# Expert 0's late tile with its tokens stationary, its early places filled from four chunks, and expert 1's entries and first weights loaded sooner

### What does this kernel compute?

```python
# attention: pooled attention (means of 4 positions) + a local one (|i - j| < 4)
x = attention(q, k, v)                       # 2304 tokens x 512
x = ((x @ w1) * (x @ w2)) @ w3 @ w_out       # 512 -> 1024 -> 1024 -> 512
logits = x @ w_gate                          # 2304 x 8
expert_idx = np.argmax(logits, axis=1)
gate_w = softmax(logits)[np.arange(N), expert_idx]
for e in range(8):
    mask = expert_idx == e
    h = np.maximum(x[mask] @ w1[e], 0.0)     # 512 -> 1024
    out[mask] = gate_w[mask, None] * (h @ w2[e])   # 1024 -> 512
```

### What was edited?

- The early places of expert 0 are filled from the first four chunks instead of five. The count so far (`seen_sum(32, ...)`) and `bump` move into the product of the last chunk, the early gather comes ahead of the listing of chunk 5, and the early rows are transposed during the second of the last three output tiles of the gated product.
- The logits, gates and entries of the last chunk are computed earlier among expert 0's hidden tiles: the transposes and the logits of its last tile stand inside hidden tiles 0 and 1, and DVE does all of the entries ahead of the low parts of hidden tiles 2 to 7.
- Expert 0's late tile: instead of 8 hidden tiles with w1 stationary and 128 tokens moving (96 matmuls of 128 columns), the tokens are stationary and w1 moves, 512 columns at a time (24 matmuls), ReLU goes into `x2_sb`, and eight transposes put the hidden rows back into columns.
- The late tile's entries have a tensor of their own (`entry_l`), so that expert 1's entries load into `entry_g` without waiting for the late gather; expert 1's w1 is loaded as soon as expert 0's w1 has been split.

```diff
@@ -196,6 +196,7 @@
     entry_g = small("entry_g", [P, M3, 2], I32)
+    entry_l = small("entry_l", [P, 2], I32)
     entry_y = small("entry_y", [P, M3, 2], I32)
@@ -291,6 +292,8 @@
         s_h, s_hhi, s_hfree = sem("s_h"), sem("s_hhi"), sem("s_hfree")
+        s_el = sem("s_el")
+        s_rows, s_relu = sem("s_rows"), sem("s_relu")
         s_y, s_yfree = sem("s_y"), sem("s_yfree")
@@ -301,7 +304,7 @@
-        SEEN_AT = (NC_ - 1) * (M3 * E_ + 15)
+        SEEN_AT = (NC_ - 2) * (M3 * E_ + 15)
@@ -429,8 +432,8 @@
-            def store_x2(c):
-                for m in range(M3):
+            def store_x2(c, tiles=range(M3)):
+                for m in tiles:
                     sp.wait_ge(s_x2free, c * M3 + m + M3 + 1)
@@ -447,24 +450,26 @@
-            def load_first(m0, m1):
-                for dst, done in ((entry_g, s_eg), (entry_y, s_ey)):
-                    sp.dma_start(dst[:, m0:m1], lists[m0 * P:m1 * P, :].rearrange("(m p) c -> p m c", p=P)
-                                 ).then_inc(done, 16)
+            def load_first(dst, done, m0, m1):
+                sp.dma_start(dst, lists[m0 * P:m1 * P, :].rearrange("(m p) c -> p m c", p=P)).then_inc(done, 16)
...
             sp.wait_ge(s_x, NC_ * KD)
+            sp.wait_ge(s_listed, 16 * (NC_ - 2) * M3)
+            load_first(entry_g[:, 0:EARLY_M], s_eg, 0, EARLY_M)
+            load_first(entry_y[:, 0:EARLY_M], s_ey, 0, EARLY_M)
             load_e1(0)
             load_e2(0)
-            sp.wait_ge(s_listed, 16 * (NC_ - 1) * M3)
-            load_first(0, EARLY_M)
-            store_x2(NC_ - 1)
+            store_x2(NC_ - 1, (0,))
+            sp.wait_ge(s_e1, KD)
+            load_e1(1)
+            store_x2(NC_ - 1, range(1, M3))
             sp.wait_ge(s_listed, 16 * NC_ * M3)
-            load_first(EARLY_M, M3)
-            for m in range(M3):
+            load_first(entry_l[:].unsqueeze(1), s_el, EARLY_M, M3)
+            for m in range(EARLY_M):
                 sp.wait_ge(s_xg[m], 16)
             load_entries(1, entry_g, s_eg)
-            sp.wait_ge(s_e1, KD)
-            load_e1(1)
+            load_first(entry_y[:, EARLY_M:M3], s_ey, EARLY_M, M3)
+            sp.wait_ge(s_xg[EARLY_M], 16)
             sp.wait_ge(s_e2, KFF)
@@ -608,7 +613,7 @@
             nc.gpsimd.sem_inc(s_entryfree, 1)
-            with po.Fori(0, NC_ - 1) as c:
+            with po.Fori(0, NC_ - 2) as c:
                 list_chunk(c)
@@ -618,21 +623,24 @@
             for m in range(M3):
-                po.wait_ge(s_stored[m], 16 * (NC_ - 1) + 16)
+                po.wait_ge(s_stored[m], 16 * (NC_ - 2) + 16)
+            po.wait_ge(s_x, NC_ * KD)
             for m in range(EARLY_M):
...
                 nc.gpsimd.indirect_dma_start(
-                    out=xg[m][:], out_offset=None, in_=x2_d[0:N - C, :],
+                    out=xg[m][:], out_offset=None, in_=x2_d[0:N - 2 * C, :],
                     in_offset=bass.IndirectOffsetOnAxis(ap=entry_g[:, m, 0:1], axis=0),
-                    bounds_check=N - C - 1, oob_is_err=False).then_inc(s_xg[m], 16)
-            list_chunk(NC_ - 1)
+                    bounds_check=N - 2 * C - 1, oob_is_err=False).then_inc(s_xg[m], 16)
+            for c in range(NC_ - 2, NC_):
+                list_chunk(c)
             for m in range(M3):
                 po.wait_ge(s_stored[m], 16 * NC_ + 16)
-            po.wait_ge(s_eg, 32)
-            for m in range(EARLY_M, M3):
-                gather(m)
+            po.wait_ge(s_el, 16)
+            nc.gpsimd.indirect_dma_start(
+                out=xg[EARLY_M][:], out_offset=None,
+                in_=x2_d, in_offset=bass.IndirectOffsetOnAxis(ap=entry_l[:, 0:1], axis=0)).then_inc(s_xg[EARLY_M], 16)
@@ -642,7 +650,7 @@
             def next_gather(e):
-                po.wait_ge(s_eg, e * 16 + 32)
+                po.wait_ge(s_eg, e * 16 + 16)
                 for m in range(M3):
@@ -822,9 +830,13 @@
-            def products(c):
+            def products(c, last=False):
...
                 for f in range(KF):
+                    if last and f == 2:
+                        pe.wait_ge(s_entry, c - 1)
+                        pe.wait_ge(s_route, SEEN_AT)
+                        seen_sum(32, s_sofar, ())
                     pe.wait_ge(s_abfree, c * KF + f + 1)
@@ -918,9 +930,11 @@
-            def hidden_tile(turn, f, c0, width):
+            def hidden_tile(turn, f, c0, width, between=None):
                 pe.wait_ge(s_hfree, turn * KFF + f + 1)
                 for k in range(KD):
+                    if between and k == KD // 2:
+                        between()
                     for n, (s, r) in enumerate(PARTS):
@@ -937,36 +951,31 @@
             LAST = NC_ - 1
-            products(LAST)
+            products(LAST, last=True)
             for m in range(M3):
...
                 x2_tile(f, 0)
-            pe.wait_ge(s_entry, LAST)
-            pe.wait_ge(s_route, SEEN_AT)
-            seen_sum(32, s_sofar, ())
+            pe.wait_ge(s_abfree, NC_ * KF + 2)
             for f in range(KF):
                 x2_tile(f, 1)
-            pe.wait_ge(s_abfree, NC_ * KF + 2)
+                if f == 1:
+                    to_columns(0, range(EARLY_M))
+            pe.wait_ge(s_wg, 32)
             for f in range(KF):
                 x2_tile(f, 2)
-                if f == 3:
+                if f == 2:
                     x2_columns(0, 1)
-                if f == 5:
-                    to_columns(0, range(EARLY_M))
-            pe.wait_ge(s_wg, 32)
-            x2_logits(0, 1)
+                if f == 6:
+                    x2_logits(0, 1)
             pe.wait_ge(s_e1, KD)
...
             for f in range(KFF):
-                hidden_tile(0, f, 0, EARLY)
-                if f == 0:
-                    x2_columns(1, 2)
-                if f == 1:
-                    x2_logits(1, 2)
-                if f == 3:
+
+                hidden_tile(0, f, 0, EARLY, between=((lambda: x2_columns(1, 2)), (lambda: x2_logits(1, 2)))[f] if f < 2 else None)
+                if f == 2:
                     ranks(LAST)
@@ -980,10 +989,23 @@
             pe.wait_ge(s_tlo, M3)
-            for f in range(KFF):
-                hidden_tile(1, f, EARLY, LATE)
-            to_columns(1)
+            for j in range(FF // D):
+                pe.wait_ge(s_hfree, KFF + 1 + j)
+                for k in range(KD):
+                    for n, (s, r) in enumerate(PARTS):
+                        mm = nc.tensor.matmul(ps[:, j, :], x_s[:, s, k, EARLY:C],
+                                              w_s[:, r, k * FF + D * j:k * FF + D * (j + 1)],
+                                              start=(k == 0 and n == 0), stop=(k == KD - 1 and n == 2))
+                mm.then_inc(s_rows, 1)
+            to_columns(1, range(2))
+            for j in range(FF // D):
+                pe.wait_ge(s_relu, j + 1)
+                for q in range(D // P):
+                    tr = nc.tensor.transpose(ps[:, j, P * q:P * (q + 1)], x2_sb[j][:, P * q:P * (q + 1)], ident[:])
+                tr.then_inc(s_h, D // P)
+            to_columns(1, range(2, M3))
             for f in range(KFF):
@@ -1255,24 +1277,29 @@
             copy_x2(LAST, 0)
+            tokens_hi(0, range(EARLY_M))
             copy_x2(LAST, 1)
             x2_columns(0)
-            tokens_hi(0, range(EARLY_M))
             copy_x2(LAST, 2)
+            x2_columns(1)
             for f in range(KFF):
                 hidden_hi(0, f, 0, EARLY)
+                e2_hi(0, f)
                 if f == 0:
-                    x2_columns(1)
-                e2_hi(0, f)
-                if f == 2:
                     gate_exp(LAST)
...
                 result(0, m)
-            for f in range(KFF):
-                hidden_hi(1, f, EARLY, LATE)
-            tokens_hi(1)
+            for j in range(FF // D):
+                act.wait_ge(s_rows, j + 1)
+                scaled(x2_sb[j][:], ps[:, j, :], ACT.Relu).then_inc(s_relu, 1)
+            tokens_hi(1, range(2))
+            for j in range(FF // D):
+                act.wait_ge(s_h, KFF + D // P * (j + 1))
+                copy(h_s[:, HI, D // P * j:D // P * (j + 1), EARLY:C], ps[:, j, :].rearrange("p (f t) -> p f t", t=P)
+                     ).then_inc(s_hhi, D // P)
+            tokens_hi(1, range(2, M3))
             e1_hi(1)
@@ -1548,6 +1575,7 @@
             LAST = NC_ - 1
+            assert chain.turn * chain.per + chain.before + chain.steps == SEEN_AT
             PER_F = M3 * E_ // (KF - 2)
@@ -1558,12 +1586,16 @@
                     chain.link(logit(m, e))
+                if f == 3:
+                    dve.wait_ge(s_sofar, 1)
+                    chain.link(ts(bump[:], ps[:, 7, 32:33], -1.0, float(EARLY), ALU.mult, ALU.add))
+                    chain.link(ts(bump[:], bump[:], 0.0, None, ALU.max))
+                    chain.link(tt(list_at[:, 0:1], list_at[:, 0:1], bump[:], ALU.add))
                 if f == KF - 2:
...
             entries(LAST - 1)
```

(35 more changed lines are left out.)

### Where does the old version spend its time?

One profiled execution on the slowest core, in us unless ns is written; L12 is line 12 of the kernel. 1 busy time (PEld: TensorE's weight loads), 2 busy tenths in 40 slices (PEclk: granted clock), 3 DMA queues, 4 the chain that ended last, 5 costly groups with the idle time before them and its releaser, 6 DMA issues.

```text
span 713.5 us, 16243 instructions
## 1 busy us (share of the span) xinstructions
PE 686.0 (96%) x6093; PEld 615.8 (86%) x6094; DVE 399.2 (56%) x952; ACT 271.0 (38%) x600; POOL 168.0 (24%) x181
## 2 busy tenths in 40 slices
PE   5999999899999999999999999789999999999996
PEld 4777777799899899898998997769889989889894
DVE  6667766742157367367376487332646657365370
ACT  5556655542212122122122223323536556355341
POOL 3787776230000100100100003121411311302011
PEclk9999999899999999999999999899999999999999
DMA  9888776800310200300200800108465576465311
GB/s 283 230 233 235 224 196 173 219 12 0 120 45 1 32 13 0 44 0 0 44 0 0 259 22 30 46 15 281 128 225 195 159 258 208 157 236 189 120 41 38
DMA packets 46489, 84.00 MB, mean 118 GB/s; under 512 B 10830, under 2 KB 21072, under 8 KB 46320
## 3 DMA queue, kind: packets, MB, share of 16 engines
q1 hardware_dynamic: 41952, 72.26, 33.8%
q0 software_dynamic: 4496, 11.18, 5.0%
HBM read 73.83 MB, written 11.18 MB: 119 GB/s over the span
## 4 chain that ended last, share of the span: by engine, by line
PE 90%; DMA 3%; DVE 3%; issue 2%; POOL 1%; ACT 1%; DVEq 0%; POOLq 0%
PE ps L820 28%; PE ps L925 16%; PE ps L933 14%; PE ps L858 12%; PE ps L696 7%; PE ps L759 3%; PE ps L721 2%; PE ps L738 2%; PE ps L742 2%; PE ps L771 2%; PE ps L711 1%; PE ps L917 1%; DMA expert_lists<-entry,slot 1%; DMA xg<-x_rows,entry_g 1%; DMA entry_g<-expert_lists 1%
## 5 line engine op out<-in xcount | busy, mean ns | idle before, releaser
L820 PE MATMUL ps<-x_s,w_s 128*128 128x384 f32 x1152 | 202.2, 335 | 0.0
L820 PEld LDWEIGHTS ps<-x_s,w_s 128*128 128x128 f32 x1152 | 200.3, 188 | 0.6 <-issue 0.2
L925 PE MATMUL ps<-x_s,w_s 128*128 128x256 f32 (+3 forms) x864 | 120.8, 300 | 2.0 <-DVE w_s L1313 1.1
L925 PEld LDWEIGHTS ps<-x_s,w_s 128*128 128x128 f32 x864 | 119.4, 190 | 3.2 <-issue 1.5
L933 PE MATMUL ps<-w_s,h_s 128*128 128x512 f32 x504 | 118.0, 394 | 0.0
L933 PEld LDWEIGHTS ps<-w_s,h_s 128*128 128x128 f32 x504 | 94.7, 190 | 19.4
L858 PE MATMUL ps<-w3o_s,h_s 128*128 128x512 f32 x432 | 102.1, 395 | 0.0
L858 PEld LDWEIGHTS ps<-w3o_s,h_s 128*128 128x128 f32 x432 | 81.2, 190 | 16.4
L1466 DVE CUSTOM_DVE_ANT_0 junk<-x_sb,wg 128x512 f32<-128x512 f32 x128 | 88.3, 690 | 4.1 <-DVE logits L1466 1.3
L604 POOL DMA_INDIRECT expert_lists<-entry,slot x18 | 20.6, 1146 | 289.1 <-DVE slot L1502 285.4
L1459 DVE TENSOR_TENSOR p_sb<-a_sb,ps 128x384 f32<-128x384 f32 x48 | 26.6, 554 | 108.3 <-ACT a_sb L1170 106.0
(11 more groups left out here) (141 smaller groups left out, 653.8 us busy)
## 6 DMA issues: line engine op xcount, KB each, us to landing
e_raw<-in_ew SPq DMA_DIRECT2D x16, 2048.0 KB, 8.3
qk_b<-in_qk SPq DMA_DIRECT2D x16, 582.0 KB, 4.5
v_b<-in_v SPq DMA_DIRECT2D x16, 288.0 KB
x_rows<-x_sb SPq DMA_DIRECT2D x18, 256.0 KB, 5.4
w_r<-in_w3t SPq DMA_DIRECT2D x16, 256.0 KB, 3.5
vw_b<-in_vwin SPq DMA_DIRECT2D x16, 240.0 KB, 3.4
vw_b<-in_vwin SPq DMA_DIRECT2D x16, 192.0 KB, 3.9
w_r<-in_wo SPq DMA_DIRECT2D x8, 256.0 KB, 5.4
```

What stands on the lines that cost most here:

```text
L820: mm = nc.tensor.matmul(ps[:, 2 * (f % 2) + w, 0:C], w_s[:, s, col:col + P], xs[:, r, k, :], start=(k == 0 and n == 0), stop=(k == KD - 1 ...
L925: mm = nc.tensor.matmul(ps[:, f % 2, 0:width], w_s[:, s, k * FF + f * P:k * FF + (f + 1) * P], x_s[:, r, k, c0:c0 + width], start=(k == 0 ...
```

### How fast was the old version?

| | before |
|---|---|
| median of 3 runs | 710.36 us (709.22 to 715.61) |
| the profiled execution | 715.3 us, its span 713.5 us |
| PE busy | 686.0 us, 96% |
| PEld busy | 615.8 us, 86% |
| DVE, ACT, POOL busy | 399.2, 271.0, 168.0 us |
| share of the chain that ended last | PE 90%, DMA 3%, DVE 3%, issue 2%, POOL 1%, ACT 1% |
| mean granted TensorE clock | 0.986 of full speed |
| a load of one expert's w1 or w2 (2048 KB), issue to landing | 8.3 us (median) |

### What was predicted before the run?

The prediction took TensorE, busy for 96% of the span, to bound the kernel. Gains of 7, 4 and 3.5 us, nearly 15 us in all, were to bring 710.4 us to 696 us, range 691 to 702.

### Did it help?

The edit saved 1.5% of the run time.

| | before | after |
|---|---|---|
| median | 711.44 us (20 runs) | 702.24 us (20 runs) |
| ratio after / before | | 0.9849, 95% interval 0.983 to 0.9868 |
| the profiled execution | 715.3 us, span 713.5 us | 703.4 us, span 701.7 us |
| PE busy | 686.0 us, 96% | 678.1 us, 97% |
| share of the chain that ended last: PE / DMA | 90% / 3% | 93% / 1% |

The kernel became 1.5% faster, 10.7 us by the ratio, which compares fast executions alone; the medians of all executions lie 9.2 us apart. In a later comparison beside the kernel before the ratio was 0.9832 (0.9799 to 0.9865).

A forecast was written before the change was run, and what follows sets the result against it.

The forecast's parts named there:

- The early gather: Before the early rows' transposes: closing the early list one chunk sooner removes PE's 4.65 us wait and slower clock, gaining 7 us.
- The late gather: At the late rows' transposes: earlier slots of the last chunk clear PE's 2.77 us wait, gaining 3 to 4 us with clock.
- a loss at hidden tile 4: Among expert 0's early hidden tiles: hidden tile 4 pays some 0.8 us for DVE's delayed low parts.
- The late tile: Expert 0's late tile: 24 matmuls replace 96, saving 5.1 us; with added transposes and waits, net 3.5 us.
- The way to slower: After the end: over 128 tokens from chunks 5 and 6 run the overflow loop once, about 25 us, giving 720 us.
- The three gains: The early gather, The late gather and The late tile: 7, 4 and 3.5 us, together nearly 15 us.
- every us that PE starts expert 1 sooner should come off the end: Experts after expert 0 run gap-free, so time won before expert 1 shortens the kernel equally, nearly 15 us.
- the wait at expert 1's start: At expert 1's start: its w1, split later, costs some 0.4 us of waiting instead of 1.09.

### Why was the prediction right in direction and mechanism, and where its sum was off?

I forecast 696 us, range 691 to 702, and faster by over 1%; it came to 702.24 us, a quarter of a us above the range, and 1.5% faster by the ratio, which from the 710.4 us that I started from gives 699.6, inside the range. The main cause of the gain is that the early gather no longer stands on the path. Before, TensorE waited 4.65 and 0.40 us for rows that were listed, re-read and gathered only after the fifth chunk's entries, and then went on at a lower clock (0.55 from the first of these transposes to the first hidden matmul, 0.87 over the stage); with four chunks the rows lie ready, and from the first output matmul to the first hidden matmul it takes 18.70 us in place of 26.53. With the five chunks put back alone, that stage took 28.34 us at a clock of 0.82, the next one 1.5 us more, and the kernel took 711.84 us, 0.9979 of the time before (0.9942 to 1.0016).

- The early gather: 7 us forecast, 7.8 in the stage. Putting it back costs more (11.1 us): the gather then took 6.6 us instead of 3.5, beside the load of expert 1's weights that the change had moved ahead. That this load is the reason is argued, not shown by a run of its own.
- The late gather: 3 to 4 us forecast, 4.6 by the stages (0.3 and 4.3). With the last chunk's entries put back into the old order alone, the wait for the late rows returned with 2.09 us (2.77 before), and the stretch up to expert 1 was 2.5 us longer. Of the 2.1 us that this leaves, 0.7 are the shorter wait and 1.4 the clock behind it: from the first of the late transposes to the late tile's first matmul it took 3.40 us in the kernel before (clock 0.51 there), and 2.03 in that run (clock 1.00). Of the 0.8 us that I had put down as a loss at hidden tile 4, 0.50 came, while a wait of 0.90 at hidden tile 7 went: the early hidden tiles became 0.3 us shorter.
- The late tile: 3.5 us net forecast, 3.2 in the stage, and 3.3 when it was put back alone. The old form took 10.83 us for 96 matmuls, 113 ns each, with 128 columns moving under each weight load and the weight loads busy for all of these 10.83 us; the new form has 24 and takes 5.75. The Trainium skill, "TensorE: Matmul & The Clock Gate", section "LDWEIGHTS (loading the stationary operand)", gives the time of a load in ns as its columns / 1.2, by which I estimate 107 ns for 128 columns; the trace's 113 ns per pair of load and matmul is close to that and agrees with a stream paced by its loads. Net of the stall told below, the new tile keeps only 1.3 us by the traces, and the times show none: with the old tile put back the kernel took 702.25 us, 0.9817 of the time before.
- The way to slower that I had named, a run of the overflow loop, didn't come: the early gather moved 0.41 MB instead of 0.52, so some 54 places stayed empty, and the late tile held their tokens.
- The three gains (7, 3 to 4 and 3.5 us forecast) came out, each within about 0.8 us. The step that failed is the first one, "every us that PE starts expert 1 sooner should come off the end". Expert 1 starts 15.5 us sooner after the start of the last chunk's product (I had said nearly 15), but 2.0 of them are lost again up to expert 2, at whose first matmul TensorE stands 1.87 us with nothing to wait for; and I had put the wait at expert 1's start at 0.4 us where it is 0.96. Removing 64 matmuls with their weight loads (and one wait) moved the expert loop in TensorE's program by 129 instructions. With 129 idle instructions put in ahead of the loop, the stall at expert 2 was gone and the wait at expert 1 was 0.19 us, 2.8 us less up to expert 2, and the kernel took 697.63 us, 0.9744 of the time before; with 256 put in, the stall was back with 1.73 us. Of the eight traces it stands (1.45 to 1.93 us) in the five whose loop lies at the changed kernel's place or 256 instructions on (within one instruction), and is absent from the three whose loop lies where the kernel before has it (within one instruction). In the five a code transfer of 16 KB lands 0.05 to 0.50 us ahead of expert 2's first matmul, and in the three 0.7 to 1.4 us ahead of it, while expert 1's results still run. So that the place of the code decides is shown; that TensorE stands still until its code arrives is read from these times. The Trainium skill, "Runtime: NRT & Kernel Launch", section "Instruction fetch mechanics", says that instructions come in 16 KiB blocks of 256 and that a taken branch out of the loaded window has to fetch before it goes on; the sizes and the returning stall agree with it.

By the traces 13.5 us should be left of the 15.5, and 10.7 (9.4 to 12.1) and 12.0 (9.6 to 14.3) were measured. In the two profiled executions the spans differ by 11.8 us: the 13.5, less 1.8 by which the last product starts later (397.05 us against 395.25). That lag arises ahead of the change, where the code of all eight traces is the same. In three of them, the two of the changed kernel and the one with the late tile put back, the product starts at 397.05 to 398.15 us, and TensorE waits 1.5 to 1.9 us for ACT at 140 to 142 us, near the end of attention; in the other five it starts at 394.32 to 395.25, and this wait is 0.3 us or less. Why the changed kernel falls on the late side both times stays open; it may be chance.

### What carries over to other kernels?

Where an engine that is busy 96% of the time stands still, look at what the wait's data had to go through (entries, list, re-read, gather) and close the input earlier, even at the price of empty places; count what the lower clock behind the wait costs with it (here 5.05 us of waiting and 2.8 us more). Read the changed stretch and the code behind it apart: a change that shortens an engine's program moves every loop behind it, and a jump that was free can cost 2 us with no semaphore to show it ("issue" in the profile). Where the moving side of a matmul is 128 columns wide and the weight loads are busy throughout, try swapping the operands and paying for the transposes: 10.83 us of matmuls became 5.75, and the transposes and waits behind them grew from 1.1 to 3.1 us.

### What did the runs show of the hardware that I had not expected?

- A stall of 1.45 to 1.93 us at one jump of the expert loop comes and goes with the place of the code: absent with 128 and 129 instructions more ahead of the loop, back with 256. It stands where TensorE first enters the loop's path for 256 tokens, at expert 2; later experts start without it, the first on the path for 384 tokens (571.90 us in the changed kernel) too. Each of the eight traces also has one stand of 1.6 to 3.1 us without a releaser between 120 and 135 us, ahead of the change; no run looked into it.
- Four semaphore increments behind every three 512-column matmuls cost TensorE next to nothing (18.79 against 18.70 us for the 72 matmuls and what stands among them); eight cost it 0.27 to 0.43 us after almost every group, and the stage 10 us.
- A gather of the same 256 rows took 3.5 us from issue to landing in the kernel before, where nothing else moved, and 6.6 us beside a weight load of 2048 KB.
